# The mixture's second product in matmuls of 256 columns instead of 512

**Trace summary.** How to read it: one execution, slowest core, us unless ns; L and a number is a source line. 1 busy time by engine, 2 the same in 40 slices (tenths; PEclk the granted TensorE clock), 3 DMA queues, 4 the chain that set the end, 5 groups by cost and what they waited for, 6 DMA issues and landing times.

```text
span 2031.0 us, 28487 instructions
## 1 busy us (share of the span) xinstructions
PE 1987.7 (98%) x11101; PEld 1808.0 (89%) x11101; DVE 1007.8 (50%) x1741; ACT 518.9 (26%) x912; POOL 0.8 (0%) x7
## 2 busy tenths in 40 slices
PE   7999999998899999999999999999999999999999
PEld 6999999998788898889888898989888888888988
DVE  6554553456545654564364445544543554355433
ACT  4333342443211221221122112211221221122111
POOL 0000000000000000000000000000000000000000
PEclk9999999999999999999999999999999999999999
DMA  5111120145223431234322334223441244322330
GB/s 183 60 62 48 37 84 1 63 166 179 101 119 120 151 135 35 100 140 140 109 83 101 119 109 159 67 77 119 152 140 50 81 141 140 109 90 82 140 140 31
DMA packets 60174, 211.48 MB, mean 104 GB/s; under 512 B 6144, under 2 KB 6144, under 8 KB 60032
## 3 DMA queue, kind: packets, MB, share of 16 engines
q1 hardware_dynamic: 60032, 209.49, 29.8%
HBM read 188.24 MB, written 21.23 MB: 103 GB/s over the span
## 4 chain that ended last, share of the span: by engine, by line
PE 94%; DVE 3%; ACT 1%; issue 1%; DMA 1%; SPq 0%; ACTq 0%; DVEq 0%
PE ps L774 39%; PE ps L737 34%; PE ps L631 10%; PE ps L649 9%; PE ps L570 1%; PE ps L591 1%; DVE stage L1258 1%; ACT stage L983 1%; PE ps L669 0%; DVE folded L1254 0%; PE ps L577 0%; DVE relu L1332 0%; DMA x<-in_w_out 0%; DMA xf<-folded_out 0%; DMA attention<-in_k 0%
## 5 line engine op out<-in xcount | busy, mean ns | idle before, releaser
L774 PE MATMUL ps<-w_dn_hi,hid_lo 128*128 128x512 f32 x1008 | 400.9, 398 | 0.0
L774 PE MATMUL ps<-w_dn_lo,hid_hi 128*128 128x512 f32 x1008 | 399.2, 396 | 0.0
L774 PE MATMUL ps<-w_dn_hi,hid_hi 128*128 128x512 f32 x1008 | 393.2, 390 | 1.6 <-DVE gate L1294 1.3
L737 PE MATMUL ps<-xe,w_pair_hi 128*128 128x384 f32 x1536 | 392.6, 336 | 0.6 <-DVE c_even_lo L1380 0.5
L737 PEld LDWEIGHTS ps<-xe,w_pair_hi 128*128 128x128 f32 x1536 | 282.0, 188 | 34.9 <-DVE c_even_lo L1380 1.0
L737 PE MATMUL ps<-xf,w_pair_hi 128*128 128x384 f32 x1152 | 296.0, 338 | 15.2 <-issue 7.0
L737 PE MATMUL ps<-xe,w_pair_lo 128*128 128x384 f32 x768 | 256.7, 334 | 0.0
L737 PEld LDWEIGHTS ps<-xf,w_pair_hi 128*128 128x128 f32 x1152 | 211.5, 189 | 35.7 <-issue 15.4
L774 PEld LDWEIGHTS ps<-w_dn_hi,hid_lo 128*128 128x128 f32 x1008 | 189.3, 188 | 40.6
L774 PEld LDWEIGHTS ps<-w_dn_hi,hid_hi 128*128 128x128 f32 x1008 | 190.0, 189 | 23.1 <-DVE gate L1294 1.6
L774 PEld LDWEIGHTS ps<-w_dn_lo,hid_hi 128*128 128x128 f32 x1008 | 189.6, 188 | 20.5
(11 more groups left out here) (133 smaller groups left out, 2314.0 us busy)
## 6 DMA issues: line engine op xcount, KB each, us to landing
xe<-folded_out SPq DMA_DIRECT2D x96, 768.0 KB, 4.7
xf<-folded_out SPq DMA_DIRECT2D x72, 768.0 KB, 5.0
raw_up<-in_w SPq DMA_DIRECT2D x32, 512.0 KB, 4.2
raw_dn<-in_w SPq DMA_DIRECT2D x32, 512.0 KB, 3.6
folded_out<-stage SPq DMA_DIRECT2D x21, 768.0 KB, 3.2
out<-x_or_acc SPq DMA_DIRECT2D x18, 256.0 KB, 2.0
attention<-in_q SPq DMA_DIRECT2D x17, 256.0 KB, 2.8
attention<-in_k SPq DMA_DIRECT2D x17, 256.0 KB, 3.8
```

What stands on the lines that cost most here:

```text
L737: last = nc.tensor.matmul(bank, w_pair[p][w][:, WEIGHT_OF[idx], c * P:(c + 1) * P], x_of(idx)[:, x, c * TILE:(c + 1) * TILE], start=(begin ...
L774: last = nc.tensor.matmul(ps[:, 2 + kk, :], h[x][:, cols_of], w_dn[w][:, 2 * pp + s_, :], start=(pp == 0 and s_ == 0 and m == 0), stop=(pp ...
```

**Old kernel.**

| what | value |
|---|---|
| time, median of 3 runs | 2034.56 us (2030.18 to 2037.4) |
| the profiled execution's own time; its span | 2032.9 us; 2031.0 us |
| granted TensorE clock, mean of the span | 0.995 |
| PE busy; PEld busy | 1987.7 us (98%); 1808.0 us (89%) |
| VectorE busy; ScalarE busy | 1007.8 us (50%); 518.9 us (26%) |
| chain that ended last: PE; of it line 774; line 737 | 94%; 39%; 34% |
| matmuls of line 774 | 3456 (3 x 1008 and 3 x 144), some 390 to 398 ns each in the records |
| weight loads of line 774 | 3456, some 188 ns each in the records |

**Task.**

```python
def _moe2_ref(x, w_gate, w1, w2):          # N, D, E, F = 2304, 512, 8, 1024
    ...                                    # P: gate, normalised over rows and columns 8 times
    out = np.zeros((N, D), dtype=np.float32)
    for e in range(E):
        h = np.maximum(x @ w1[e], 0.0)
        ye = h @ w2[e]
        out += P[:, e:e + 1] * ye
    return out.astype(np.float32)
```

**Change tried.** Each matmul of 512 moving columns is issued as two matmuls of 256 columns into the two halves of the same bank. Both have the same stationary operand, and it is loaded for each.

```diff
                     for m, (x, w) in enumerate(((0, 0), (0, 1), (1, 0))):
-                        last = nc.tensor.matmul(ps[:, 2 + kk, :], h[x][:, cols_of], w_dn[w][:, 2 * pp + s_, :],
-                                                start=(pp == 0 and s_ == 0 and m == 0),
-                                                stop=(pp == PAIRS - 1 and s_ == 1 and m == 2))
+                        for half in range(2):
+                            n_ = slice(half * HALF, (half + 1) * HALF)
+                            last = nc.tensor.matmul(ps[:, 2 + kk, n_], h[x][:, cols_of], w_dn[w][:, 2 * pp + s_, n_],
+                                                    start=(pp == 0 and s_ == 0 and m == 0 and half == 0),
+                                                    stop=(pp == PAIRS - 1 and s_ == 1 and m == 2 and half == 1),
+                                                    skip_group_check=True)
                 last.then_inc(sum_done, 1)
```

**Estimate beforehand.** It took TensorE to bound the mixture from end to end, with 94% of the chain of waits. 2 to 3 ns more on each of 6912 matmuls, 14 to 20 us, gave 2050 us, between 2028 and 2115 us.

**After the run.** The kernel now needs 2.7% more time.

The changed kernel took 2089.68 us (median of 4 runs, 2088.95 to 2091.31) against 2034.45 us in the same comparison: a ratio of 1.0274 (95% interval 1.0255 to 1.0294), 55.2 us longer.

A forecast was written before the change was run, and what follows sets the result against it.

The forecast's parts named there:

- The failed step: TensorE in the mixture: its changed matmul spacing goes straight into the time, and no other wait has to be moved.
- The spacing: Second product's matmuls: 0.45 ns per column, two halves stay at 0.232 us, the weight load just fits under 0.116 us.
- the missing slack: Weight load under a 256-column matmul: about 5 ns to spare, not everywhere enough; 2 to 3 ns more per matmul.
- The dearer cases: Weight loads not hidden: 0.125 us with handover costs 62 us, about 2097 us; exposed for the whole record, some 500 us.
- The strongest case on the other side: Second product's matmuls: load stays hidden, spacing proportional, 2034 us, not slower; chance of within 0.3% was 0.35.

**Why the prediction was partly right and mostly too low.**

**Main cause of the outcome.** Of the 55.2 us, some 32 us were lost at the four jumps back of TensorE's loop, and 23 us in the matmuls' spacing. The added instructions moved the loop's head to just ahead of the end of a 16 KB packet of instructions, so TensorE waited twice for code at each jump: 3.2 to 3.5 us, four matmuls, then 4.0 to 5.0 us. With the granted clock at 0.50 from the end of the first wait on, a jump cost 10.6 us instead of 2.5. Moving the loop by 48 idle instructions, with the cut matmuls kept, took 27 us back (2062.69 us). Moving it by 120 in the kernel with 512-column matmuls added 23.5 us (2060.11 against 2036.65). Writing the loop out took 39 us off the changed kernel (2050.4 us). Part of the first wait's growth, from 1.3 to 2.0 us up to 3.2 to 3.5, came with neither run that moved the loop; it is some 6 of the 32 us, and its cause stays open. In the kernel before one instruction packet came at the first jump (it landed at 1071.7 us, and TensorE resumed 1.8 us later); in the changed kernel two came, 0.24 us apart (the second landed at 1081.0 us, and TensorE resumed 2.1 us later). That one of the two holds code past the loop's end and delays the other is argued, not shown.

**The failed step** was the first: "What the change does to TensorE's own spacing goes straight into the time; no other wait has to be moved." It looked at the matmuls as work and not as code. The kernel before already waited on issue at line 737, four times for 7.0 us in all, once at each jump, and 1656 added instructions ahead of a loop were bound to move its head. The waits were there to be read; that the second wait hangs on where in a packet the loop begins was not, and took runs to show.

**The spacing: the mechanism held, and the size was near.** It said that a matmul takes 0.45 ns per column, that two halves stay at 0.232 us, and that the weight load of 0.11 us just fits under 0.116 us. It gave 2 to 3 ns a matmul for the missing slack, 14 to 20 us. Measured were 3.3 ns a matmul and 23 us. With the columns cut into 384 and 128 the load showed itself: the 128-column slot took 0.116 us and the kernel 2253.7 us. So 256 columns are about the smallest matmul that such a load lets run at its own pace at the full clock. Whether the last 3 ns are the load's or a fixed cost of a matmul stays open.

**The dearer cases.** The prediction also priced a load of 0.125 us, at 2097 us, which came near the measured time by accident: it needs 0.250 us for a pair of 256-column matmuls, and the pair took 0.239. A load exposed for its whole record, some 500 us, did not occur: the loads start 0.11 to 0.12 us apart.

**The strongest case on the other side**, a spacing wholly proportional and 2034 us, did not occur either. The changed kernel without TensorE's jumps still took 2050.4 us, above the 2036.65 us of the kernel before with its jumps.

**The range** went up to 2115 us and held the time, but its centre of 2050 us was 40 us low: 32 us of jumps, and the rest in the spacing.

**What to carry to other kernels.**

Whoever cuts an instruction in two should check two prices: whether the shorter matmul still covers a weight load (here 0.116 us, about 256 columns of this type at the full clock), and what the added code does to fetching. Where a profile shows waits on issue at a loop's jump, any change of the number of instructions ahead of it can move the time (here by 1.2 to 1.3%), and a comparison of two kernels then measures the place of the loop too. Shifting the loop by a few dozen idle instructions, or writing it out, tells the two apart.

**What the runs showed of the hardware that was not expected.**

- The price of a jump back depended on the loop's place: 2.5 us, 10.6 us after the change, 3.5 us with 48 instructions more, and 7.6 us with 120 more in the kernel before.
- The packet behind the loop's first one is not there when TensorE resumes. At the first jump of the changed kernel TensorE resumed at 1083.15 us, no instruction packet of queue 8 started from 1079.8 to 1086 us, one started at 1086.84, and TensorE went on at 1089.45. It came as late before the change, 2.6 to 3.3 us after TensorE had resumed, and cost nothing there. Why it comes so late stays open.
- TensorE's loop of 1872 matmuls and loads was fetched anew in each iteration before the change too: four such packets started from 1100 to 1200 us, inside the loop.
- The slower clock adds to the price of a wait for code: in the changed kernel the two waits at a jump sum to 7.8 us on average, and a jump costs 10.6.
